# Low parts of the first network's weights as identity products on TensorE, spread over six lead steps, with a reordered step and inputs laid out by place

## The chip, the core and the metric

The program runs on one core of one Trainium2 chip. Its time is device microseconds of that core from start to end of an execution. TensorE is called PE in the profile, VectorE DVE, ScalarE ACT, GpSimd POOL, and SyncE, which issues nearly all the DMAs, SP. Every engine executes its own instructions strictly in the order written and waits on semaphores.

## The reference

Three computations follow each other. Shapes are `q, k, v, a_re, a_im: (4, 8, 768, 48)`; the networks see 3072 tokens of width 384.

```python
mag = np.sqrt(a_re * a_re + a_im * a_im)
scale = np.minimum(mag, 0.999) / (mag + 1e-06)
a_re_n, a_im_n = (a_re * scale, a_im * scale)
for t in range(S):                       # S = 768, complex decay per head and row
    new_re = ar * S_re - ai * S_im
    new_im = ar * S_im + ai * S_re
    S_re, S_im = (new_re + kv, new_im)   # kv: outer product of k and v
    y[:, :, t] = np.einsum('bhd,bhde->bhe', q[:, :, t], S_re)
...
xn = x / rms * rms_g                     # first network, d_ff 1536
g = xn @ w_gate
x = (g * sigmoid(g)) * (xn @ w_val) @ w_out
...
h = x @ w_in                             # second network, d_ff 2048
out = (np.maximum(h, 0) + np.log1p(np.exp(-np.abs(h)))) @ w_out
```

## The kernel before, in words

**Attention.** The time axis is cut into units of 128 tokens: 6 per batch, `NU` = 24 in all, each with all 8 heads. Of a unit `n`, DVE with help from ACT works out the products of the decays ("preparation": `newton`, `inverse`, `limits`, `scale`, `scaled_a`, three `scan`s, pairs, fours, `total`, `after_...`, `frame_...`, `last`, `middle`, `odd`, `even`), and multiplies them into keys and queries (`keys`, `queries`, written to `pk`). `pk` goes to DRAM (`store_pk`) and comes back with heads on another axis as `mm`, in two halves of four heads (`load_mm(m, hf)`). Then, for each half `hf` of unit `m`, PE transposes the keys (`kt_of`, ACT copies them in `kt_copy`), makes `scores`, DVE applies the causal mask (`mask`), decays the running state (`decay`), and PE makes the outputs and the state's increment (`outputs`). ACT copies the output (`y_copy`) and DVE adds the increment (`state_add`). The result is normalized (`x_sums` on ACT, `x_mean` to `x_norm` on DVE), transposed on PE (`xt_of`) and split into a high part `xh` (ACT, `xh_of`) and a low part `xl` (DVE, `x_low`).

**Split products.** A product of the networks is made of three fp32r matmuls: high weight by high input, low weight by high input, high weight by low input (`split_product`). So every weight is needed in two parts. The high part is a copy by ACT into the fp32r array `slab` (`w1_hi`); the low part is the loaded weight minus the high part, which POOL computes (`w1_lo`, line 501). There are 12 blocks `f` of the first network with three kinds each: 36 tiles of 128x384.

**Steps.** All engines walk through the same steps. Step `n` prepares unit `n`, does the attention of unit `m = n - 1` and the normalization of `x = n - 2`. Steps 0 to 5 are the lead: no network runs yet, and the low and high parts of the weights are made in steps 2 to 5, three blocks in each. From then on each step also carries three blocks of the first network on one tile `T` of 512 tokens (four steps to a tile): `gate_val` (two kinds, 18 matmuls), ACT's `silu` and `hi`, DVE's `p_of`, POOL's `lo`, and `out_block` (9 matmuls). Steps 6 to 23 have all of it; six more steps have only the network. Then comes the second network, which has neither attention nor preparation. The order within a step is written out by hand per engine in the functions `step`.

**Names.** `dprep`, `aprep`, `afront` count the steps of the preparation on DVE and ACT. Line 819 is the helper behind most DVE operations, so they are told apart by their tiles. `stage1` is an area in `ytile` into which the weights are loaded (`load_w1`, line 349).

Of the kernel before, what the change touches and what calls it, by code (L numbers as in the profile page):

```python
# [61 lines left out]
class Chain:  # L62
# [28 lines left out]
ACT_FRONT = "sq ln r0 r02"  # L91
ACT_PREP = "w2 sc2 nim lnp g0"
DVE_PREP = (
# [36 lines left out]
def program(nc, a_d, kq_d, v_d, w1_d, w2_d, g_d, fa_d, fv_d, out_d):  # L130
    ctx = ExitStack()
    with ctx:
# [28 lines left out]
        front = sb("front", [P, 3, NJ * CH])  # L161
        prep = sb("prep", [P, 10, NJ * CH])
# [34 lines left out]
        zero = sb("zero", [P, CH])  # L197
# [27 lines left out]
        w_hi, w_lo = sem("w_hi"), sem("w_lo")  # L225
        w2_loaded = [sem(f"w2_loaded{i}") for i in range(3)]
# [61 lines left out]

        def by_place(ap):
            return ap.rearrange("p z (c i) -> p z i c", i=BK)  # L290
# [21 lines left out]
        def _(sp):  # L312
# [32 lines left out]
            def load_w1(f):  # L345
                for kind in range(3):

                    after((w_lo, 3 * f + kind + 1))
                    sp.dma_start(stage1[:, kind, :], w1_d[f, kind]).then_inc(w_loaded[kind], 16)
# [10 lines left out]
            def step(n, m, par, w1=None):  # L360
                if w1 is not None:
                    load_w1(w1)
                if m is not None:
                    load_v(m)
                    load_mm(m, 0, 1 - par)
                    load_mm(m, 1, 1 - par)
                if n is not None:
                    load_kq(n)
                if w1 is not None:
                    load_a(n + 1)  # L370
                    load_w1(w1 + 1)
                    load_w1(w1 + 2)
                elif n is not None and not (isinstance(n, int) and n + 1 >= NU):
                    load_a(n + 1)
# [28 lines left out]
            step(0, None, 0)  # L403
# [3 lines left out]
            step(1, 0, 1)  # L407
            with sp.Fori(0, 2) as k:
                step(2 * k + 2, 2 * k + 1, 0, w1=6 * k)
                step(2 * k + 3, 2 * k + 2, 1, w1=6 * k + 3)  # L410
# [53 lines left out]
        def _(pool):  # L464
# [3 lines left out]
            pool.memset(zero[:, :], 0.0).then_inc(const_ready, 1)  # L468
# [22 lines left out]
            pool.sem_inc(w_lo, 3)  # L491

            for counter, start in ((xt_done, 1), (xh_done, 1), (xl_done, 1), (silu_done, 1),
                                   (y_stored, 16), (o_stored, 16)):
# [36 lines left out]
            with pool.Fori(0, F1) as f:  # L531
                w1_lo(f)
# [15 lines left out]
        def _(act):  # L548
# [3 lines left out]
            def front_sq(n):  # L552
# [3 lines left out]
                need(act, dprep.sem, dprep.at("scan2", n - 1))  # L556
# [11 lines left out]

            def mid_w2(n):
# [9 lines left out]
            def w_rsqrt(n):  # L579
# [4 lines left out]
                done(act.activation(g0[:, :], lnp[:, :], ACT.Exp, scale=-0.5), aprep)  # L584

# [61 lines left out]
            def step(n, m, x, par=0, col=0, T=None, i=0, w1=None, last=False):  # L647
# [21 lines left out]
                if m is not None:  # L669
                    kt_copy(m, 0)  # L670
                if more:
                    front_sq(n + 1)
                    front_ln(n + 1)
                    front_r0(n + 1)
                if T is not None:
# [5 lines left out]
                if x is not None:  # L681
                    xh_of(x, par, col, T)
# [6 lines left out]
                if w1 is not None:  # L689
                    w1_hi(w1 + 2)  # L690
# [4 lines left out]
                if last:  # L695
                    w2_hi_of(3 * i + 1)
                if m is not None:
                    y_copy(m, 1)

# [870 lines left out]
```

## Time and profile before

| | |
|---|---|
| median of 3 runs | 1287.45 us (1284.3 to 1287.48) |
| the profiled execution | 1289.8 us, span of its instructions 1288.1 us |
| busy in the span | PE 1117.6 us (87%), DVE 751.8 (58%), ACT 617.9 (48%), POOL 307.4 (24%) |
| lead | up to the sixth store of `pk`, at 187.13 us |
| steps 6 to 23 | 18 steps, stores of `pk` from 223.97 to 757.55 us |
| after that | network steps without attention, then the second network, to 1288.1 us |

Busy shares are averages over stages that have different limits, so the rows further down are taken from one lead step and from one later step. Times in rows are microseconds from the start of the span; a step's start is taken as the issue of the store of `pk` that ends the step before it. Matmuls overlap in the pipe, so the distance between two starts tells more than one duration.

### The profile page before, as it was taken

The numbers are of one execution on the slowest core, as the hardware profiler recorded it, in microseconds if no ns is written. First come the engines' busy times: TensorE is split into PE (matmuls) and PEld (weight loads), VectorE is DVE, ScalarE is ACT, GpSimd is POOL, SyncE is SP. The second block draws the span as 40 slices with busy tenths as digits, with TensorE's granted clock in tenths as the row PEclk, the third lists the DMA queues.
The fourth block names the chain that finished last, engine by engine and source line by source line (L and its number), as shares of the span: only waits on it lengthen the run. The fifth ranks groups of instructions, "written<-read, shape, count | busy, mean of one in ns | idle before, by whom it ended". The sixth has DMA issues, their size and how long they took to land.

```text
span 1288.1 us, 18819 instructions
## 1 busy us (share of the span) xinstructions
PE 1117.6 (87%) x5495; PEld 940.5 (73%) x5495; DVE 751.8 (58%) x2204; ACT 617.9 (48%) x1136; POOL 307.4 (24%) x260
## 2 busy tenths in 40 slices
PE   0444469999999899989898999998999999999996
PEld 0444457777777777777777788887888888888885
DVE  7788878798888798889889841121222222222211
ACT  2233334444444444444444433345666666666664
POOL 0023331111111111111111111464333333333332
PEclk9999998898999899999899899999999999999999
DMA  2444442242333323333332230232010101010000
GB/s 70 118 134 129 130 117 55 75 122 79 88 104 93 91 70 113 91 85 96 95 99 83 68 93 1 77 119 87 1 50 1 50 1 50 0 49 0 24 1 25
DMA packets 63850, 91.22 MB, mean 71 GB/s; under 512 B 4624, under 2 KB 53648, under 8 KB 63760
## 3 DMA queue, kind: packets, MB, share of 16 engines
q1 hardware_dynamic: 63760, 90.15, 24.2%
q8 instruction: 41, 0.67, 0.2%
q14 instruction: 49, 0.40, 0.1%
HBM read 60.89 MB, written 29.24 MB: 70 GB/s over the span
## 4 chain that ended last, share of the span: by engine, by line
issue 30%; PE 26%; DVE 19%; DMA 11%; POOL 9%; SPq 2%; ACT 1%; DVEq 1%; POOLq 0%; ACTq 0%
PE gbank L1303 13%; POOL pl L539 9%; DVE prep L819 8%; DMA rows_scratch<-pk 6%; DMA mm<-rows_scratch 5%; DVE pk L819 4%; PE xbank L1332 3%; PE xbank L1331 3%; PE ybank L1303 3%; PE xbank L1335 2%; SPq L336 1%; DVE xn L1039 1%; PE sbank L1343 1%; DVE state L1002 1%; DVE at L1009 1%
## 5 line engine op out<-in xcount | busy, mean ns | idle before, releaser
L1303 PE MATMUL gbank<-xh,slab 128*128 128x512 f32 x1296 | 426.0, 411 | 1.9 <-issue 1.9
L1303 PE MATMUL ybank<-ph,slab 128*128 128x512 f32 x1020 | 319.2, 394 | 4.9 <-ACT ytile L645 4.0
L1303 PEld LDWEIGHTS gbank<-xh,slab 128*128 128x128 f32 x1296 | 255.4, 200 | 55.1 <-issue 2.1
L1303 PE MATMUL gbank<-xl,slab 128*128 128x512 f32 x648 | 262.2, 405 | 0.0
L514 POOL TENSOR_TENSOR pl<-hid,ph 128x512 fp32r<-128x512 f32 x72 | 107.3, 1490 | 535.9 <-ACT ph L638 535.9
L1303 PEld LDWEIGHTS ybank<-ph,slab 128*128 128x128 f32 x1020 | 189.3, 189 | 43.0 <-issue 5.6
L1303 PE MATMUL ybank<-pl,slab 128*128 128x512 f32 x510 | 199.3, 391 | 0.0
L539 POOL TENSOR_TENSOR pl<-hid,ph 128x512 fp32r<-128x512 f32 x96 | 125.7, 1309 | 267.0 <-ACT ph L756 267.0
L1187 DVE SCALAR_TENSOR_TENSOR hid<-gbank,hid 128x512 f32<-128x512 f32 x72 | 49.8, 691 | 214.4 <-ACT hid L747 214.4
L1303 PEld LDWEIGHTS gbank<-xl,slab 128*128 128x128 f32 x648 | 128.6, 198 | 29.1
L1050 DVE TENSOR_TENSOR hid<-gbank,hid 128x512 f32<-128x512 f32 x72 | 49.7, 691 | 115.7 <-PE gbank L1303 112.8
L1303 PEld LDWEIGHTS ybank<-pl,slab 128*128 128x128 f32 x510 | 96.0, 188 | 20.6
L1311 PE MATMUL xbank<-ident,mm 96*128 96x96 f32 x192 | 28.1, 275 | 90.5 <-DMA mm<-rows_scratch 85.6
L638 ACT ACTIVATE ph<-hid 128x512 fp32r<-128x512 f32 x72 | 44.9, 623 | 109.4 <-PE ybank L1303 95.9
L819 DVE TENSOR_TENSOR prep<-prep 128x384 f32<-128x384 f32 (+2 forms) x264 | 94.9, 389 | 1.7
L1311 PEld LDWEIGHTS xbank<-ident,mm 96*128 96x128 f32 x192 | 21.7, 156 | 101.1 <-issue 96.9
L756 ACT ACTIVATE ph<-hid 128x512 fp32r<-128x512 f32 x96 | 60.6, 631 | 71.9 <-DVE hid L1187 70.3
L1331 PE MATMUL xbank<-v_in,at 128*128 128x48 f32 x384 | 84.3, 306 | 11.8 <-DVE at L1009 10.4
L1332 PE MATMUL xbank<-state,mm 96*128 96x48 f32 x384 | 87.0, 313 | 0.0
L1331 PEld LDWEIGHTS xbank<-v_in,at 128*128 128x128 f32 x384 | 69.9, 227 | 17.4 <-DVE at L1009 13.5
L501 POOL TENSOR_TENSOR slab<-ytile,slab 128x384 f32 x36 | 40.5, 1146 | 139.2 <-ACT slab L617 138.7
L1332 PEld LDWEIGHTS xbank<-state,mm 96*128 96x128 f32 x384 | 71.0, 230 | 0.0
(124 smaller groups left out, 1561.9 us busy)
## 6 DMA issues: line engine op xcount, KB each, us to landing
rows_scratch<-pk SPq DMA_DIRECT2D x24, 771.0 KB, 5.0
mm<-rows_scratch SPq DMA_DIRECT2D x96, 192.8 KB, 4.0
a_in<-in_a SPq DMA_DIRECT2D x24, 384.0 KB, 5.3
kq_in<-in_kq SPq DMA_DIRECT2D x24, 384.0 KB, 4.9
ytile<-in_w SPq DMA_DIRECT2D x36, 192.0 KB, 4.3
prep<-in_w SPq DMA_DIRECT2D x32, 192.0 KB, 2.6
y_scratch<-ytile SPq DMA_DIRECT2D x7, 768.0 KB, 5.8
v_in<-in_v SPq DMA_DIRECT2D x24, 192.0 KB, 4.6
```

What stands on the lines that cost most here:

```text
L501: pool.tensor_tensor(slab[:, slot + 1, :], stage1[:, kind, :], slab[:, slot, :].bitcast(F32), ALU.subtract).then_inc(w_lo, 1)
L514: pool.tensor_tensor(pl[:, f % 2, :], hid[:, f % 2, :], ph[:, f % 2, :].bitcast(F32), ALU.subtract).then_inc(lo_done, 1)
L539: pool.tensor_tensor(pl[:, f % 2, :], hid[:, f % 2, :], ph[:, f % 2, :].bitcast(F32), ALU.subtract).then_inc(lo2_done, 1)
L638: act.activation(ph[:, f % 2, :], hid[:, f % 2, :], ACT.Copy).then_inc(hi_done, 1)
L756: act.activation(ph[:, f % 2, :], hid[:, f % 2, :], ACT.Copy).then_inc(hi2_done, 1)
L819: tick(dve.tensor_tensor(out, a, b, op))
L1050: dve.tensor_tensor(hid[:, f % 2, :], gbank[(2 * f + 1) % 3][:, :], hid[:, f % 2, :], ALU.mult).then_inc(p_done, 1)
L1187: dve.scalar_tensor_tensor(out=hid[:, f % 2, :], in0=hbank[f % 4][:, :], scalar=0.0, in1=hid[:, f % 2, :], op0=ALU.max, op1=ALU.add).then_ ...
L1303: last = pe.matmul(out, slab[:, slot + part, cols], x, start=f, stop=l)
L1311: last = pe.transpose(xbank[:, h * 2 * D:(h + 1) * 2 * D], mm[:, hf * HH + h, 0:CH], ident[0:2 * D, 0:2 * D])
L1331: pe.matmul(xbank[:, h * D:(h + 1) * D], at[:, h, :], v_in[:, head, :], start=True, stop=False)
L1332: pe.matmul(xbank[:, h * D:(h + 1) * D], mm[:, head, CH:2 * CH], state[:, head, :], start=False, stop=True)
```

## The change

1. Low parts of the first network's weights. POOL's subtraction is gone. PE makes `identity * weight - identity * high part` in a PSUM bank (`rest`), the first product in fp32 and the second in fp32r, and ACT copies it to `slab` (`w1_lo`). The work is spread two blocks to a step over steps 0 to 5, not three over steps 2 to 5.
2. Inputs by place. `a_re, a_im` arrive with place and block exchanged, so that `scaled_a` reads and writes contiguously. The scans need the order of time: ACT writes the squared magnitudes (`sn`, by `in_time`) and the squared scale into that order, and ACT copies the scans' products into row order (`products_by_row`), so that `query` is contiguous.
3. The order of a step. `xt_of`, `xh_of` and `x_low` come late; `state_add(m, 1)` moves into the next step; `decay` is cut in two halves; `p_of(3i)` comes after `scaled_a`, `p_of(3i + 1)` before the mask, `sum_of(n + 1)` much earlier; `load_a` is issued between the two halves of `mm`. The lead has a function of its own on DVE (`lead`).

```diff
@@ SP
                     load_mm(m, 0, 1 - par)
+                if n is not None and not (isinstance(n, int) and n + 1 >= NU):
+                    load_a(n + 1)
+                if m is not None:
                     load_mm(m, 1, 1 - par)
...
-            def w1_lo(f):
-                for kind in range(3):
-                    pool.wait_ge(w_hi, 3 * f + kind + 1)
-                    slot = 6 * f + 2 * kind
-                    pool.tensor_tensor(slab[:, slot + 1, :], stage1[:, kind, :], slab[:, slot, :].bitcast(F32),
-                                       ALU.subtract).then_inc(w_lo, 1)
...
@@ ACT
+            def in_time(n):
+                need(act, dprep.sem, dprep.at("scan2", n - 1))
+                done(act.activation(by_time(sn[:, :]), by_place(front[:, 0, :]), ACT.Copy), afront)
...
-                done(act.activation(SC2, SC, ACT.Square), aprep)
+                done(act.activation(by_time(SC2), by_place(SC), ACT.Square), aprep)
...
+            def products_by_row(n):
+                done(act.activation(rows(SC2), PR.rearrange("p (j b i) -> p j i b", j=NJ, i=BK), ACT.Copy), aprep)
...
+            def w1_lo(f):
+                for kind in range(3):
+                    act.wait_ge(w_diff, 3 * f + kind + 4)
+                    act.activation(slab[:, 6 * f + 2 * kind + 1, :], gbank[kind][:, 0:DM], ACT.Copy).then_inc(w_lo, 1)
...
@@ DVE
-                tt(A_at[:, 2:0:-1], by_place(a_in[:, :, :]), by_place(prep[:, 3:4, :]).broadcast_to([P, 2, BK, NC]),
-                   ALU.mult, "sc", n)
+                tt(A[:, 2:0:-1, :], a_in[:, :, :], prep[:, 3:4, :].broadcast_to([P, 2, NJ * CH]), ALU.mult, "sc", n)
...
-            def decay(m):
-                dve.wait_ge(mm_loaded[0], 32 * (m + 1))
-                dve.wait_ge(mm_loaded[1], 32 * (m + 1))
-                need(dve, s_added, 2 * m)
...
+            def decay(m, hf):
+                dve.wait_ge(mm_loaded[hf], 32 * (m + 1))
+                need(dve, s_added, 2 * m + hf - 1)
...
@@ PE
+            def rest(f):
+                for kind in range(3):
+                    pe.wait_ge(w_hi, 3 * f + kind + 1)
+                    pe.wait_ge(w_lo, 3 * f + kind + 1)
+                    w = gbank[kind][:, 0:DM]
+                    pe.matmul(w, ident[:, :], stage1[:, kind, :], start=True, stop=False)
+                    pe.matmul(w, minus[:, :], slab[:, 6 * f + 2 * kind, :], start=False, stop=True).then_inc(w_diff, 1)
...
+                if w1 is not None:
+                    rest(w1)
...
+                if w1 is not None:
+                    rest(w1 + 1)
                 if T is not None:
                     out_block(T, 3 * i + 2)
+                if x is not None:
+                    xt_of(x, m)
                 if m is not None:
                     outputs(m, 1)
```

The next four pieces are what stands in a row on an engine. The first is PE in a lead step of before, from the second half's transposes to the next loop turn; `mm` is the reloaded keys and queries, `at` the masked scores, `kt` the transposed keys.

```order
L1311 MATMUL xbank<-ident,mm 128x96 x4
L1320 MATMUL sbank<-mm 128x128 x4
L1327 REGISTER_ALU
L1331 MATMUL xbank<-v_in,at 128x48
L1332 MATMUL xbank<-state,mm 128x48
...
L1335 MATMUL xbank<-v_in,kt 96x48 x4
L1419 REGISTER_ALU
```

The same place after the change (`ytile` holds the loaded weights, `slab` the high parts, `xn` the normalized result):

```order
L1420 MATMUL xbank<-ident,mm 128x96 x4
L1429 MATMUL sbank<-mm 128x128 x4
L1494 ISA
L1497 MATMUL gbank<-ytile,ident 128x384
L1498 ISA
L1498 MATMUL gbank<-slab,minus 128x384
...
L1452 MATMUL sbank<-ident,xn 128x128 x3
L1435 REGISTER_ALU
L1440 MATMUL xbank<-v_in,at 128x48
L1441 MATMUL xbank<-state,mm 128x48
```

Six products of `rest` and the transposes of `xn` now stand between the second half's scores and its outputs; another six products stand ahead of the first half's transposes.

In a step with the network, DVE of before has this from the mask of the first half on (`hid` from `gbank` is `p_of`, `state` from `xbank` is `state_add`, `front` is `sum_of`, `xl` is `x_low`):

```order
L1009 TENSOR_TENSOR at<-sbank,causal 128x512
L1002 TENSOR_TENSOR state<-state,mm 96x384
...
L1050 TENSOR_TENSOR hid<-gbank,hid 128x512
L823 TENSOR_TENSOR front<-front 128x384
...
L1015 TENSOR_TENSOR state<-xbank,state 96x192
L819 TENSOR_TENSOR prep<-prep 128x48 x2
L819 TENSOR_TENSOR prep<-prep,p 128x2x48 x2
L819 TENSOR_TENSOR prep<-prep 128x48 x2
L1044 TENSOR_TENSOR xl<-sbank,xh 128x3x128
L1050 TENSOR_TENSOR hid<-gbank,hid 128x512
```

After the change the first half's decay and the second `p_of` stand ahead of that mask, and `sum_of` close behind it:

```order
L1015 TENSOR_TENSOR state<-state,mm 96x192
L831 TENSOR_TENSOR ga<-prep 128x3x16 x2
L1063 TENSOR_TENSOR hid<-gbank,hid 128x512
L831 TENSOR_TENSOR prep<-ga 128x2x48 x2
L1022 TENSOR_TENSOR at<-sbank,causal 128x512
L831 TENSOR_TENSOR gb<-prep 128x3x16 x2
L1035 TENSOR_SCALAR xs<-xs 128x1
L831 TENSOR_TENSOR prep<-gb 128x2x48 x2
L835 TENSOR_TENSOR front<-front 128x384
```

What moved: DVE meets the wait for `mm` and the wait for the next unit's squares earlier, and `x_low` is no longer ahead of the third `p_of`.

## Rows read from the trace of the kernel before

**Rows 1.** Windows: busy PE, PEld, DVE, ACT, POOL; then PEclk, DMA share, GB/s.

```profile
123.70:156.50 32.80, 15.94 (x75) 14.83 (x75) 27.09 (x83) 11.55 (x28) 10.15 (x9) 1.00 0.46 131
391.00:422.00 31.00, 28.82 (x161) 24.32 (x162) 26.76 (x87) 13.34 (x28) 4.56 (x3) 0.94 0.32 88
...
366.00:373.00 7.00, 7.00 (x37) 5.94 (x36) 4.56 (x23) 4.66 (x8) 1.28 (x1) 0.76 0.01 2
```

**Rows 2.** Timeline of SP's queue: start us, issue us; the stores of `pk`.

```profile
154.31 0.38 SPq L343 DMA_DIRECT2D rows_scratch<-pk  x1
187.13 0.38 SPq L343 DMA_DIRECT2D rows_scratch<-pk  x1
381.35 0.38 SPq L343 DMA_DIRECT2D rows_scratch<-pk  x1
412.44 0.38 SPq L343 DMA_DIRECT2D rows_scratch<-pk  x1
757.55 0.38 SPq L343 DMA_DIRECT2D rows_scratch<-pk  x1
```

**Rows 3.** Waits of the whole run: us in total, times, longest us.

```profile
DVE hid L1050 <- PE gbank L1303: 112.8, 33, 5.4
```

**Rows 4.** Timeline of DVE in a later step: start, us, line, tiles, idle before.

```profile
386.88 0.41 DVE L858 TENSOR_TENSOR_SCAN prep<-front,prep 128x128 f32<-128x128 f32 x1
...
387.65 1.52 DVE L858 TENSOR_TENSOR_SCAN prep<-front,prep 128x128 f32<-128x128 f32 x1
...
392.60 0.69 DVE L1009 TENSOR_TENSOR at<-sbank,causal 128x512 f32<-128x512 f32 x1 [0.56 <-PE sbank L1320]
...
400.37 0.35 DVE L1015 TENSOR_TENSOR state<-xbank,state 96x192 f32<-96x192 f32 x1 [0.67 <-ACT xnat L604]
...
404.95 0.69 DVE L1050 TENSOR_TENSOR hid<-gbank,hid 128x512 f32<-128x512 f32 x1 [2.38 <-PE gbank L1303]
...
406.09 0.92 DVE L819 TENSOR_TENSOR prep<-prep,kq_in 128x384 f32<-128x384 f32 x1
```

**Rows 5.** Timeline of PE in the same step.

```profile
391.12 0.52 PE L1311 MATMUL xbank<-ident,mm 96*128 96x96 f32 x4 [1.25 <-DMA mm<-rows_scratch]
391.48 1.08 PE L1320 MATMUL sbank<-mm 96*128 96x128 f32 x8
...
396.14 0.54 PE L1343 MATMUL sbank<-ident,xn 128*128 128x128 f32 x3 [1.51 <-DVE xn L1039]
...
399.06 1.20 PE L1303 MATMUL gbank<-xh,slab 128*128 128x512 f32 x2
...
403.36 0.63 PE L1303 MATMUL gbank<-xh,slab 128*128 128x512 f32 x2
...
404.05 0.62 PE L1303 MATMUL gbank<-xh,slab 128*128 128x512 f32 x2
```

**Rows 6.** Timeline of DVE in the last lead step.

```profile
159.20 1.54 DVE L819 TENSOR_TENSOR prep<-a_in,prep 128x768 f32<-128x768 f32 x1
...
162.22 1.22 DVE L858 TENSOR_TENSOR_SCAN prep<-front,prep 128x128 f32<-128x128 f32 x1
...
177.19 0.35 DVE L1015 TENSOR_TENSOR state<-xbank,state 96x192 f32<-96x192 f32 x1 [2.97 <-ACT xnat L604]
...
182.90 0.68 DVE L1009 TENSOR_TENSOR at<-sbank,causal 128x512 f32<-128x512 f32 x1
...
185.14 1.03 DVE L819 TENSOR_TENSOR pk<-prep,kq_in 128x384 f32<-128x384 f32 x2
```

**Rows 7.** Timeline of PE in the last lead step.

```profile
164.81 1.97 PE L1320 MATMUL sbank<-mm 96*128 96x128 f32 x8
...
171.94 0.50 PE L1331 MATMUL xbank<-v_in,at 128*128 128x48 f32 x2
```

**Rows 8.** Timeline of POOL and of ACT's start on the squares, last lead step.

```profile
161.90 3.60 POOL L501 TENSOR_TENSOR slab<-ytile,slab 128x384 f32 x3 [12.04 <-ACT slab L617]
...
168.01 0.84 ACT L557 ACTIVATE front<-a_in 128x768 f32<-128x768 f32 x1 [2.46 <-DMA a_in<-in_a]
```

More of the change, by code:

```diff
@@ L670, in step @@
                     kt_copy(m, 0)
+                if n is not None:
+                    products_by_row(n)
                 if more:
@@ L1063, in step @@
                     limits(n)
+                if m is not None and not (isinstance(m, int) and m == 0):
+                    state_add(m - 1, 1)
+                if n is not None:
                     scale(n)
+                    scaled_a(n)
                 if T is not None:
@@ L1067, in step @@
                 if n is not None:
+                    scan(n, 0)
+                    pairs_re(n)
+                    scan(n, 1)
+                    pairs_im(n)
+                    scan(n, 2)
+                    pairs(n)
+                    limit_end(n)
+                    fours_products(n)
+                    fours(n)
+                    total_products(n)
+                if m is not None:
+                    decay(m, 0)
+                if n is not None:
+                    total(n)
@@ new lines, in step @@
+                if T is not None:
+                    p_of(T, 3 * i + 1)
+                if n is not None:
+                    after_products(n, 1)
+                if m is not None:
+                    mask(m, 0)
+                if n is not None:
+                    after_sums(n, 1)
+                if x is not None:
+                    x_mean(x)
+                if n is not None:
+                    after_products(n, 2)
+                if n is not None and not (isinstance(n, int) and n + 1 >= NU):
+                    sum_of(n + 1)
@@ new lines, in step @@
+                if m is not None:
+                    state_add(m, 0)
+                if n is not None:
+                    middle_products(n)
+                    query(n)
+                    middle(n)
+                if T is not None:
+                    p_of(T, 3 * i + 2)
+                if n is not None:
+                    odd_products(n)
+                if m is not None:
+                    mask(m, 1)
+                if n is not None:
+                    odd(n)
+                    even_products(n)
+                    even(n)
@@ new lines, in step, with lead @@
+                if x is not None:
+                    x_low(x, par, col)
+                if n is not None:
+                    keys(n, 0)
+                    keys(n, 1)
+                    queries(n, 0)
+                    queries(n, 1)
+            def lead(n, m, x, par=0, col=0):
+                if n is not None:
+                    newton(n)
+                    inverse(n)
+                    limits(n)
+                if m is not None and not (isinstance(m, int) and m == 0):
+                    state_add(m - 1, 1)
+                if n is not None:
+                    scale(n)
@@ L1106, in step @@
                     end_root(n)
-                if T is not None:
-                    p_of(T, 3 * i + 1)
-                if n is not None and not (isinstance(n, int) and n + 1 >= NU):
-                    sum_of(n + 1)
+                if m is not None:
+                    mask(m, 0)
+                if x is not None:
+                    x_norm(x)
                 if n is not None:
@@ L1116, in step @@
                     frame_sums(n)
-                if T is not None and i == 0:
-                    y_out(T)
+                if m is not None:
+                    decay(m, 1)
                 if n is not None:
```

170 lines of the change are left out of this document (103 added, 67 removed), and 6 rows, old and new, of the table DVE_PREP.

## The prediction

> **What bounds the kernel now.** I read the stores of `pk` first, since one ends each step. The lead's steps repeat every 187.13 - 154.31 = 32.82 us; the 18 steps with everything in them take 757.55 - 187.13 = 570.42 us, 31.7 each, and the one at 381.35 takes 31.09 [rows 2]. Those 18 steps are 44% of the span, so they decide.
>
> The windows say that neither PE (28.82 of 31.00) nor DVE (26.76) is full [rows 1]. The timelines say why. From here on a time with a plus counts from the store's issue. The stored `pk` must land, be reloaded as `mm`, and PE starts on it at 391.12, +9.8, after 1.25 us of idling [rows 5]. DVE waits 0.56 us for the scores and masks them at 392.60, +11.25. From there to the next store are 412.44 - 392.60 = 19.84 us of DVE's own queue, with two waits in it: 0.67 us for the copied output and 2.38 us for the third gate product [rows 2, 4]. PE for its part waits 1.51 us for the normalized `xn` ahead of the first outputs [rows 5], and behind that its granted clock falls (0.76 over 366 to 373, where full is 1.00) [rows 1]: two 512-column matmuls then take 1.20 us [rows 5]. So it is a ring: store, reload, mask, DVE, store; PE's stall inside it reaches DVE as a wait for a gate product, 112.8 us of them in the run [rows 3].
>
> In the lead the ring is the same without a network. DVE waits 2.97 us for the output of the first half [rows 6]. POOL's three subtractions (3.60 us) [rows 8] lie on top of DVE work: a scan beside them takes 1.22 us, in a later step alone 0.41 [rows 4, 6].
>
> **The change part by part, later steps.** The same ring, new order. Up to `mm` at +9.8 nothing is gained: DVE gets there at about +9 (it did 10.7 us of work before its mask, `scaled_a` included, and 1.1 of that was the scan at 1.52 beside POOL instead of 0.41 [rows 4]), and now waits for `mm` at `decay(m, 0)`. What is queued behind that wait: the rest of `total`, the second `p_of`, one pair of products, the mask, together 1.5 us after the landing, so the mask stands at +11.3, where it stood. Contiguous `scaled_a` therefore earns nothing here: its time is covered by the transfer.
>
> From the mask to the store, 19.84 us now:
> - the wait of 2.38 for the third gate product goes. PE no longer stands 1.51 us ahead of the first outputs, so its gate product ends about 1.5 us sooner, and if the clock stays up another 1.5 us sooner; DVE reaches it only about 0.5 us sooner. Value 2.4, bounds 1.5 and 2.4;
> - the wait of 0.67 for the output goes: 0.7;
> - the second `p_of` has moved ahead of the mask. Its price is the third one's, 0.69, of which 0.6 to the next start: 0.6;
> - `query` at 0.92 [rows 4] reads and writes rows now. A contiguous pass over 384 elements does not stand in my rows; the nearest is the mask, 512 elements in 0.69, so 0.5: 0.4 gained, bounds 0 and 0.45;
> - half of `decay` has moved ahead of the mask: 0.2;
> - against it: `sum_of(n + 1)` now stands 1.3 us behind the mask, at +12.7, and needs the next unit's squares. ACT can start them when `a_in` has landed and the transposed keys and the scans' products are copied, about +12, and a square takes 0.84 [rows 8]: 0.2 to 0.6 of waiting, I take 0.4. And one more of POOL's three subtractions may fall on DVE work that has no slack, at the scan's price of 1.1: I take 1.0, bounds 0 and 2.2.
>
> 19.84 - 2.4 - 0.7 - 0.6 - 0.4 - 0.2 + 0.4 + 1.0 = 16.9, and 11.3 + 16.9 = 28.2 us. The late `xt_of` could stop it, so I follow PE. A 512-column matmul at full rate takes (404.05 - 403.36) / 3 = 0.23; transposes and scores of a half 1.2, outputs of a half 2.5 [rows 5]. From `mm` at +9.8: 1.2, nine matmuls 2.1, outputs 2.5, eighteen 4.1, then 1.2, nine 2.1, the transposes of `xn` 0.5 (0.54 [rows 5]), ACT's copy 0.5 (half a square's 0.84 [rows 8] and its start): 24.0, with the semaphores between them 24.4. DVE gets to `x_low` at 28.2 less keys, queries and itself (2.0 [rows 6], 0.5, and 1.0 of POOL), +24.7. No slack, so I write 28.4. PE's own work in a step is 31.09 less its two waits of 1.25 and 1.51 and some 1.6 us of slowed matmuls [rows 5], 26.7, so it fits and waits about 1.6 us for `mm`. The term: 18 x (31.7 - 28.4) = 59 us.
>
> **The lead.** `rest` is six products a block. Four fp32 matmuls of 128 columns take 1.97 us here [rows 7]; one of 384 columns is then 0.75 of that, 1.48, and the fp32r one at most 0.75 of half the 1.20 us [rows 5], 0.45. Three of each: 5.8 us as the upper bound, and half of that, 2.9, if PE ran as fast as in the later steps (1.08 for the same four scores [rows 5]). I take 5. The first `rest` lies ahead of the reload's use and is covered but for about 0.5 us. The mask of the first half is pushed by `sum_of` waiting for the squares: now they start at 168.01, +13.7, behind a wait of 2.46 for `a_in` [rows 8]; earlier `load_a` brings them to about +12.4, the sum ends at +13.8, mask at about +15.2 and decay at +17.3, so the first outputs start as now (171.94, +17.6 [rows 7]). They give `state_add` as now (177.19, +22.9 [rows 6]). Then the second scores, and the second mask at +26.3, against 182.90, +28.6 now, when DVE was held up by POOL. So far 2.3 us are won. But behind those scores PE has the second `rest` (5), then `xt_of` (0.9, the 0.54 of the later steps at the lead's rate [rows 5]), ACT's `xh` (0.5), and only then can DVE do `x_low` (0.5), keys and queries (2.0, twice 1.03 [rows 6]): +26.1 + 8.9 = 35.0. With some credit for a rising clock in `rest`, 34.4: 1.6 us more than now, 4 steps, +6. Step 1 has no `x_low`, but its reload is issued behind three more weight loads (2 us of issuing by SP), and waits for the squares and the second scores as above: +4, my estimate. Step 0 gains 1. At the end ACT copies the last low parts after the last output, which delays the first gate product by 2. Lead: +11.
>
> At the end of the attention one tile starts right behind a late `xt_of`: +1. The 530 us after 757.55 keep their matmuls.
>
> **Sum.** -59 + 11 + 1 = -47. The profiled execution took 1289.8 us, 2.3 above the median; on the median of 1287.45 that makes **1240 us**.
>
> **A rule on the layout.** ACT's new passes (`in_time`, the squared scale, `products_by_row`) step 32 bytes between elements on one side, and no row of before has such a pass on ACT; DVE's does: `scaled_a` reads that way, 768 elements in 1.54 us [rows 6], twice the rate of the mask's 512 in 0.69 [rows 4]. Doubling ACT's 0.5 for `products_by_row` would push the squares by 0.4 and the step by 0.4, 7 us in all: inside my range.
> The Trainium skill, SBUF — State Buffer, section "SBUF: two separate sides", says that an access which goes to a new 16-byte line costs extra, which speaks against moving the strides to ACT: by it the doubled price holds and the time would be 1247.
>
> **Rivals.**
> - *The clock stays low* (PE decides). Behind every idling of more than a microsecond PE now pays some 1.6 us; it keeps one such wait, for `mm`, at 1.6 us. For it: the 0.76 behind the wait of 1.51 [rows 1, 5]. Against it: behind the wait of 1.25 the scores take 1.08, at full rate [rows 5]. Step 29.6 to 29.8: -36 + 12 = 1264. Chance 0.17.
> - *The layout or the order earns less*: `query` no faster, all of POOL's work on DVE's path: 0.4 + 1.2 more, 30.0 a step, -31 + 12: 1268. Chance 0.09.
> - *The lead speeds up.* Dense 384-column products make PE run at the later steps' rate. Then the first outputs take half of what they do (from 171.94 to 177.19 [rows 6, 7] they and two copies take 5.3), the second `rest` 2.9, and a lead step comes to about 29: -15 instead of +6, sum 1219. Against it: the lead's scores take 1.97 [rows 7] although PE is busy for half of each of its steps and PEclk prints 1.00 there [rows 1]. Chance 0.13.
> The Trainium skill, TensorE: Matmul & The Clock Gate, section "Part 1: The HAM clock gate", says that the slow state is the default and that activity releases it; by that rule this rival holds, and the time is 1219.
> - *Slower.* DVE is in order, and `decay(m, 0)` is now ahead of the second `p_of` and the mask. If the half of `mm` lands late because the load of `a_in` is issued in its midst, everything behind shifts. The gain of 3.3 a step less the lead's 0.6 is gone when it lands at +12.5 instead of +9.8; at +13 the time is 1296. Against it: the first half is issued before that load. Chance 0.09.
> - *No change*, every gain met by another wait on the ring: 0.03.
>
> **How the numbers follow.** The forecast has 0.49; its own range is 1228 to 1254. To leave out no more than 2 in 10 the range takes in the clock and layout cases and most of the fast lead: 1213 to 1274. About 0.3% (4 us) is what a measurement here can tell from no change. Faster by more: 0.49 + 0.17 + 0.09 + 0.13 = 0.88, less 0.01 for the far ends: 0.87; within: 0.04; slower: 0.09.
>
> **What would show it.** Stores of `pk` in the later steps 28 to 29 us apart; no idling of PE ahead of the transposes of `xn`; DVE's wait for the third gate product gone and a new one of 0.5 to 1.5 us for `mm`, ahead of `decay`; POOL idle in the lead and the scans there at 0.41; the lead's stores 33 to 35 us apart, with `x_low` waiting 3 to 5 us. Wrong it is if the lead's steps fall below 32, if the wait for `mm` passes 3 us, or if steps stay at 30 or above.

## The result and the profile after

The changed kernel takes **1222.99 us** (median of 4 runs, 1222.83 to 1224.62), the kernel before 1287.17 in the same job: ratio 0.9509, 95% interval 0.9492 to 0.9525. That is 64 us less, where 47 were forecast. A later job with the same two kernels gave 0.951 (0.9482 to 0.9539). Of the kernel with the low parts on PE alone, further down, the longest of ten executions (1301.1 us) is left out of median and ratio.

The head of the page of the changed kernel, and its row of the granted clock in 40 slices:

```profile
span 1221.2 us, 19123 instructions
PE 1107.5 (91%) x5603; PEld 926.9 (76%) x5603; DVE 702.5 (58%) x2227; ACT 679.5 (56%) x1221; POOL 258.6 (21%) x223
PEclk9676668999999999999999999999999999999999
```

PE is busy for 10 us less than before and POOL for 49 less; ACT has 62 us more. The stores of `pk`, one at the end of each step (the lead ends at 194.61):

```profile
160.47 0.38 SPq L348 DMA_DIRECT2D rows_scratch<-pk  x1
194.61 0.38 SPq L348 DMA_DIRECT2D rows_scratch<-pk  x1
226.39 0.38 SPq L348 DMA_DIRECT2D rows_scratch<-pk  x1
253.36 0.38 SPq L348 DMA_DIRECT2D rows_scratch<-pk  x1
280.34 0.38 SPq L348 DMA_DIRECT2D rows_scratch<-pk  x1
689.63 0.38 SPq L348 DMA_DIRECT2D rows_scratch<-pk  x1
```

Against [rows 2]: the lead ends 194.61 - 187.13 = 7.5 us later; the 18 later steps take 689.63 - 194.61 = 495.0 us instead of 570.4, 27.5 each instead of 31.7 (26.3 to 28.1 in sixteen of them, 31.8 and 31.4 in two; a typical one takes 26.9); what follows the last store takes 531.6 instead of 530.6. 75.4 - 7.5 - 1.0 = 66.9 us, the whole difference of the two spans.

The windows of one lead step and two later steps (length, busy time and count of PE, PEld, DVE, ACT, POOL, then the granted clock, the DMA share and GB/s):

```profile
160.50:194.60 34.10, 20.61 (x93) 16.91 (x93) 21.63 (x84) 14.23 (x34) 0.00 (x0) 0.65 0.40 110
253.40:280.30 26.90, 26.44 (x157) 22.58 (x156) 25.56 (x87) 15.56 (x29) 4.11 (x3) 1.00 0.43 126
334.60:361.50 26.90, 26.78 (x158) 22.81 (x158) 25.78 (x88) 15.46 (x29) 4.22 (x3) 1.00 0.37 97
```

A later step of before had PE at 28.82 of 31.00 [rows 1]. Now PE idles for half a microsecond of 26.9: the later step is PE's own work, with DVE's ring close behind it. In the lead neither PE nor DVE is near full.

The waits of the run that matter (total, times, longest):

```profile
DVE hid L1063 <- PE gbank L1412: 79.7, 19, 5.4
DVE front L835 <- ACT front L550: 40.9, 23, 6.4
```

The first was 112.8 us in 33 waits [rows 3]. The second is new: `sum_of` waits for ACT's squares in nearly every step (23 times). DVE's timeline of the later step that begins at 253.36:

```profile
262.85 0.35 DVE L1015 TENSOR_TENSOR state<-state,mm 96x192 f32<-96x192 f32 x1 [0.37 <-DMA mm<-rows_scratch]
264.30 0.68 DVE L1022 TENSOR_TENSOR at<-sbank,causal 128x512 f32<-128x512 f32 x1
266.17 0.56 DVE L835 TENSOR_TENSOR front<-front 128x384 f32<-128x384 f32 x1 [0.49 <-ACT front L550]
269.82 1.35 DVE L831 TENSOR_TENSOR frame<-cu,cw 128x3 f32<-128x3 f32 x2
272.25 0.35 DVE L1028 TENSOR_TENSOR state<-xbank,state 96x192 f32<-96x192 f32 x1
272.86 0.55 DVE L831 TENSOR_TENSOR prep<-prep,kq_in 128x384 f32<-128x384 f32 x1
277.91 1.47 DVE L831 TENSOR_TENSOR pk<-prep,kq_in 128x384 f32<-128x384 f32 x2
```

The mask stands at +10.9 (before +11.25), the store 280.34 - 264.30 = 16.0 us behind it (before 19.84 [rows 4]). The waits for the copied output and for the third gate product are gone, `query` takes 0.55 instead of 0.92, and two rows (1.35 where the lead has 0.23, 1.47 where it has 1.02) show what POOL beside DVE still costs. PE in the same step waits once, and has no idling ahead of the transposes of `xn`:

```profile
262.78 0.55 PE L1420 MATMUL xbank<-ident,mm 96*128 96x96 f32 x4 [0.46 <-DMA mm<-rows_scratch]
272.75 0.52 PE L1420 MATMUL xbank<-ident,mm 96*128 96x96 f32 x4
276.14 0.49 PE L1452 MATMUL sbank<-ident,xn 128*128 128x128 f32 x3
```

Note 272.25 and 272.75: DVE's `state_add` releases the second half's transposes at the very moment at which PE comes to them. That will matter below.

The last lead step, DVE and then PE:

```profile
174.87 0.56 DVE L835 TENSOR_TENSOR front<-front 128x384 f32<-128x384 f32 x1 [5.08 <-ACT front L550]
176.66 0.69 DVE L1022 TENSOR_TENSOR at<-sbank,causal 128x512 f32<-128x512 f32 x1
184.31 0.35 DVE L1028 TENSOR_TENSOR state<-xbank,state 96x192 f32<-96x192 f32 x1 [2.51 <-ACT xnat L604]
187.48 0.69 DVE L1022 TENSOR_TENSOR at<-sbank,causal 128x512 f32<-128x512 f32 x1 [2.28 <-PE sbank L1429]
192.16 0.56 DVE L1057 TENSOR_TENSOR xl<-sbank,xh 128x384 f32 x1 [2.00 <-ACT xh L611]
```

```profile
166.90 1.65 PE L1497 MATMUL gbank<-ytile,ident 128*128 128x384 f32 x2 [7.28 <-ACT slab L617]
172.50 1.12 PE L1429 MATMUL sbank<-mm 96*128 96x128 f32 x8
178.89 0.66 PE L1440 MATMUL xbank<-v_in,at 128*128 128x48 f32 x2 [5.27 <-DVE state L1015]
185.47 1.97 PE L1429 MATMUL sbank<-mm 96*128 96x128 f32 x8
187.23 1.49 PE L1497 MATMUL gbank<-ytile,ident 128*128 128x384 f32 x2
190.06 0.81 PE L1497 MATMUL gbank<-ytile,ident 128*128 128x384 f32 x2
190.88 0.49 PE L1452 MATMUL sbank<-ident,xn 128*128 128x128 f32 x3
```

The same scores take 1.12 us behind a block of identity products, and 1.97 behind the outputs that followed PE's wait of 5.27 us: the two levels of PE's clock, 2.4 and 1.2 GHz. Inside the second `rest` one fp32 product of 384 columns (the profile counts it as x2) goes from 1.49 to 0.81 us.

### The profile page after: what moved, and what is told of

The parts are those of the page before. It is cut to its first block, busy times and chain, and to the rows that moved or that the text cites. A ratio compares the mean times of both kernels' runs of the same rounds, so it can differ in the third digit from the quotient of the medians.

```text
span 1221.2 us, 19123 instructions
## 1 busy us (share of the span) xinstructions
PE 1107.5 (91%) x5603; PEld 926.9 (76%) x5603; DVE 702.5 (58%) x2227; ACT 679.5 (56%) x1221; POOL 258.6 (21%) x223
## 4 chain that ended last, share of the span: by engine, by line
PE 33%; issue 30%; DVE 13%; POOL 10%; DMA 7%; ACT 5%; DVEq 1%; SPq 0%; POOLq 0%; ACTq 0%
PE gbank L1412 12%; POOL pl L531 10%; PE ybank L1412 8%; DVE prep L831 4%; DVE pk L831 3%; PE sbank L1429 2%; PE gbank L1497 2%; DMA rows_scratch<-pk 2%; PE xbank L1440 2%; PE xbank L1441 2%; DMA a_in<-in_a 2%; DMA ytile<-in_w 2%; PE xbank L1420 1%; PE xbank L1444 1%; ACT front L550 1%
## 5 line engine op out<-in xcount | busy, mean ns | idle before, releaser
L1412 PE MATMUL gbank<-xh,slab 128*128 128x512 f32 x1296 | 405.5, 394 | 3.9 <-issue 2.4
L1412 PEld LDWEIGHTS gbank<-xh,slab 128*128 128x128 f32 x1296 | 242.0, 189 | 53.1 <-issue 2.5
L1412 PE MATMUL gbank<-xl,slab 128*128 128x512 f32 x648 | 253.9, 392 | 0.0
L508 POOL TENSOR_TENSOR pl<-hid,ph 128x512 fp32r<-128x512 f32 x72 | 99.0, 1375 | 656.2 <-ACT ph L643 656.2
L531 POOL TENSOR_TENSOR pl<-hid,ph 128x512 fp32r<-128x512 f32 x96 | 125.7, 1310 | 267.9 <-ACT ph L768 267.9
L1440 PE MATMUL xbank<-v_in,at 128*128 128x48 f32 x384 | 76.2, 282 | 26.5 <-DVE state L1015 26.5
L1497 PE MATMUL gbank<-ytile,ident 128*128 128x384 f32 x72 | 46.4, 741 | 54.5 <-ACT slab L617 54.5
L1441 PE MATMUL xbank<-state,mm 96*128 96x48 f32 x384 | 79.0, 289 | 0.0
L759 ACT ACTIVATE hid<-hid,one 128x512 f32<-128x512 f32 x96 | 69.4, 723 | 3.2
L1497 PEld LDWEIGHTS gbank<-ytile,ident 128*128 128x128 f32 x72 | 19.3, 292 | 62.4 <-ACT slab L617 42.6
L755 ACT ACTIVATE hid<-gbank 128x512 f32<-128x512 f32 x72 | 43.0, 597 | 39.6 <-PE gbank L1412 39.6
```

The lines of the kernel that those rows point to most:

```text
L508: pool.tensor_tensor(pl[:, f % 2, :], hid[:, f % 2, :], ph[:, f % 2, :].bitcast(F32), ALU.subtract).then_inc(lo_done, 1)
L531: pool.tensor_tensor(pl[:, f % 2, :], hid[:, f % 2, :], ph[:, f % 2, :].bitcast(F32), ALU.subtract).then_inc(lo2_done, 1)
L759: act.activation(hid[:, f % 2, :], hid[:, f % 2, :], ACT.Ln, bias=one[:, 0:1]).then_inc(l_done, 1)
L1412: last = pe.matmul(out, slab[:, slot + part, cols], x, start=f, stop=l)
L1440: pe.matmul(xbank[:, h * D:(h + 1) * D], at[:, h, :], v_in[:, head, :], start=True, stop=False)
L1441: pe.matmul(xbank[:, h * D:(h + 1) * D], mm[:, head, CH:2 * CH], state[:, head, :], start=False, stop=True)
```

## The experiments

Twelve kernels in three jobs, each job beside the kernel before. Ratios compare best, since the kernel before itself read 1293, 1292 and 1289 us in them. The column "lead" has the store that ends step 5 and "later" the mean of steps 6 to 23, both from the profiled execution (before 187.1 and 31.69; changed 194.6 and 27.50, and again 196.0 and 27.66). The profiled execution can lie some microseconds off the median: 8 above it for the low parts on PE, 7 above for the layout, 4 below for the filler.

| kernel | median us | ratio to before, 95% interval | lead | later |
|---|---|---|---|---|
| changed, again | 1226.0 | 0.951 (0.9482-0.9539) | 196.0 | 27.66 |
| before + late `xt_of` | 1250.1 | 0.9678 (0.964-0.9716) | 187.6 | 29.33 |
| before + low parts on PE | 1286.7 | 0.9958 (0.9925-0.9992) | 181.2 | 32.29 |
| before + layout | 1281.7 | 0.9909 (0.9879-0.9938) | 186.3 | 31.54 |
| changed, `xt_of` early | 1319.2 | 1.0205 (1.0154-1.0256) | 197.2 | 32.88 |
| the same with filler | 1271.6 | 0.9881 (0.9841-0.9922) | 194.4 | 29.92 |
| changed, low parts on POOL | 1219.4 | 0.9428 (0.9389-0.9468) | 189.7 | 27.57 |
| changed, old layout | 1229.8 | 0.9516 (0.9477-0.9556) | 197.9 | 27.70 |
| changed, `sum_of` late | 1211.4 | 0.9368 (0.9331-0.9405) | 188.7 | 27.19 |
| changed, `load_a` late | 1249.2 | 0.9694 (0.9656-0.9732) | 200.6 | 28.66 |
| another lead | 1186.6 | 0.9178 (0.9139-0.9217) | 153.4 | 27.61 |
| another lead, `sum_of` late | 1175.8 | 0.914 (0.9101-0.9179) | 152.4 | 27.18 |

My theory: the later steps gain because PE no longer stands in front of `xn`, and they are now PE's own work; the lead loses to the order of its waits. Rivals: DVE's ring still sets the later step (then the layout and every microsecond of DVE count); the low parts or the layout bring the gain; the clock is a side effect.

**Yardstick.**

> The changed kernel itself, unaltered, as a yardstick on the chip of these runs. Expected: 1223 us within 0.3%, ratio to the kernel before 0.951.

As expected.

### One part alone, put into the kernel before

**Late transposes.** In steps with a network, `xt_of`, `xh_of` and `x_low` where the change has them:

```diff
@@ PE
                     out_block(T, 3 * i + 1)
-                if x is not None:
+                if x is not None and T is None:
                     xt_of(x, m)
                 if m is not None:
...
                     out_block(T, 3 * i + 2)
+                    if x is not None:
+                        xt_of(x, m, late=True)
```

> The kernel before with one part of the change alone: in the steps with a network the transposes of xn, ACT's copy of them and x_low come late. Theory (the stall of 1.51 us and the slow clock behind it reach DVE as the wait of 2.38 us for the third gate product): later steps 31.7 to about 29.7 us, 18 x 2.0 = 36, time about 1251. Rival (x_low at the end of the step waits instead, and state_add(m, 1) behind it, since PE has no slack there): 31 to 31.7, time 1275 to 1287.

Measured 0.9678, 3.2% or 42 us: two thirds of the whole effect from this one move, 29.33 us a step where 29.7 was expected. The rival is refuted. The waits of DVE for gate products fall from 112.8 us in the run [rows 3] to:

```profile
DVE hid L1052 <- PE gbank L1308: 77.9, 22, 5.4
```

**Low parts on PE.** POOL's subtraction gone, `rest` on PE and `w1_lo` on ACT, two blocks a step:

> The kernel before with the low parts of the first network's weights as identity products on PE, two blocks a step over six lead steps, order and layout of before. Theory: later steps unchanged at 31.7; the lead gives up POOL's contention (about 3 us a step), pays 10 us of products beside it of which the second block's 5 stand behind the second scores, where x_low is already done and DVE has its last 8 us of work; lead step about 31.5, steps 0 and 1 +5 in all; time 1280 to 1288. Rival (products in front of the outputs stretch the lead as in the changed kernel): lead step 34, time 1297.

Measured 0.9958, about 5 us. The lead ends 6 us sooner (steps of 30.7), later steps no better. In the old order the second `rest` behind the scores doesn't lengthen the lead, so the rival is refuted: the products by themselves don't make a lead long. In the new order they do, as the low parts on POOL show further down.

**Layout.** Inputs by place, with `in_time` and `products_by_row`:

> The kernel before with the inputs by place alone: scaled_a and query contiguous, in_time and products_by_row on ACT. My forecast had scaled_a earn nothing (DVE then waits for mm) and query 0.4 us a step, against products_by_row ahead of the squares: about 18 x 0.3 = 5 us, time about 1282. Rival (DVE's whole work counts): 18 x 1.0 = 18 us, time 1269. Third: the strided passes on ACT delay what DVE waits for, and the time is 1287 or above.

Measured 0.9909, 10 to 12 us: between the first two expectations. Some of `scaled_a` probably did count; no run takes `scaled_a` and `query` apart.

The three alone make 3.2 + 0.4 + 0.9 = 4.5 of the 4.9%, each within 0.3 to 0.4. That doesn't make the rest of the order small, since two effects of it cancel. By their stores the three alone would end the lead 0.5 later, 6.0 sooner and 0.8 sooner, together 6 us sooner; the changed kernel ends it 7.5 us later. And of the 75 us that its later steps gain, late transposes give 42 and the layout by its time about 10. So the rest, with what the parts do to each other, costs some 14 us in the lead and gives some 20 us behind it. These two figures are estimates from sums and differences of runs, with several microseconds of scatter in them.

### One part taken back

**`xt_of` early again** (with `xh_of` and `x_low`; all else as changed):

> The changed kernel, but in the steps with a network the transposes of xn stand ahead of the first outputs again, with ACT's copy and DVE's x_low in their early places. Theory (PE's stall ahead of xn and the slowed clock behind it were what the move took away, 1.5 us each): later steps 27.5 to 29.5 us, +36, time about 1259, PEclk below 0.9 in each later step. Rival (the new order of DVE alone brings xn early enough, so PE doesn't stall): 27.5 to 28.0, time 1223 to 1232.

Measured 1319.2 us, slower than before the change: 32.88 us a step, 5.4 more, where 2 were expected (5.0 by the two ratios, 1.0205 and 0.951). PE of one step, and the window behind its wait:

```profile
312.59 0.54 PE L1456 MATMUL sbank<-ident,xn 128*128 128x128 f32 x3 [2.42 <-DVE xn L1054]
315.88 1.20 PE L1414 MATMUL gbank<-xh,slab 128*128 128x512 f32 x2
314.00:318.00 4.00, 4.00 (x21) 3.61 (x21) 3.65 (x16) 1.61 (x2) 0.96 (x1) 0.60 0.00 0
```

```profile
321.40 0.69 DVE L1065 TENSOR_TENSOR hid<-gbank,hid 128x512 f32<-128x512 f32 x1 [3.05 <-PE gbank L1414]
```

The mechanism is the one of [rows 4, 5], but larger: the new order has the second `p_of` and `sum_of` ahead of `x_norm`, so `xn` starts at +14.4 instead of +14.0, PE is through with the matmuls ahead of it half a microsecond sooner, and it stands 2.42 us instead of 1.51. The new order of DVE and the early transposes don't go together.

**Filler in the stall.** The same kernel with

```diff
+                        filler(m, par)
                         xt_of(x, m, early=True)
...
+                for r in range(10):
+                    pe.matmul(sbank[:, :], slab[:, 0, 0:P], xh[:, par, 0, :], start=True, stop=True)
```

> The kernel of e2_xt_early (transposes of xn ahead of the first outputs) with ten dense 512-column matmuls (2.3 us at full rate) put into PE's stall ahead of the transposes; their result is overwritten and used by nobody, and nothing else changes. Theory (what a stall costs is itself and then about as much again, because the granted clock drops to 0.60 for 4 us behind it; the filler removes the second part alone): the wait of DVE for the third gate product shrinks from 3.1 to about 1 us, later steps 32.9 to about 30.8, time 1319 - 18 x 2.1 = about 1281. Rival (the stall alone costs, the clock is a side effect off the path): 1315 to 1325, or above it by what the filler overruns the stall.

```profile
300.83 2.43 PE L1464 MATMUL sbank<-xh,slab 128*128 128x512 f32 x10
303.51 0.55 PE L1456 MATMUL sbank<-ident,xn 128*128 128x128 f32 x3 [0.25 <-DVE xn L1054]
284.00:313.30 29.30, 28.98 (x168) 24.57 (x167) 26.37 (x88) 15.50 (x29) 4.29 (x3) 1.00 0.33 89
```

Measured 1271.6, where 1281 was expected: 48 us less (42 by the ratios, since the two kernels ran in different jobs) for work that nobody uses, with `xn` no earlier. Steps are 29.92 us, fifteen of the eighteen between 29.2 and 29.5, and the granted clock of the step shown is 1.00. So of 5.4 us that the early transposes cost a step, 3.0 are the clock, and 2.4 the stall (or what fills it). By the ratios instead of the profiled executions it is 2.3 of 5.0. And 26.9 + 2.43 = 29.3: with the clock up a later step is the sum of PE's work, so in the changed kernel's typical step PE is the bound.

**Old layout**, with strided `scaled_a` and `query` and without the two passes on ACT:

> The changed kernel, but a arrives in order of time again: scaled_a and query strided on DVE (+0.6 and +0.4 us a step), no in_time and no products_by_row on ACT, squared scale contiguous. Theory (a later step is PE's own work, 26.7 us, and DVE has about a microsecond of slack): later steps within 0.3 us of 27.5, lead step about 1 us shorter, since the squares start 0.9 earlier; time 1215 to 1224. Rival (DVE's ring still sets the later step): 18 x 1.0 = +18 less 4 in the lead, time about 1237.

Measured 0.9516 against 0.951: no difference that can be told, later steps 27.70. The rival (ring of DVE, 18 us) is refuted. The lead didn't get the microsecond back that I expected. Without the pass ahead of them the squares do follow `kt_copy` 0.9 sooner, but `kt_copy` itself is later in the last lead step, +12.7 instead of +12.3, so the mask is only 0.3 earlier, and `query` behind it takes 0.3 longer. Why `kt_copy` is later, no run shows; `scaled_a`, 0.6 longer, stands ahead of it on DVE.

**Low parts on POOL**, two blocks a step:

> The changed kernel, but the low parts of the first network's weights are subtracted by POOL again, two blocks a step over the same six steps; no identity products. Theory (the lead's last leg is PE's second rest, ahead of the transposes of xn; later steps are bound by PE): lead step 34.1 to about 31.5 us, later steps unchanged at 27.5 mean, time 1222.99 - 4 x 2.6 - 1 = about 1211. Rival (the dense products pay for themselves by raising PE's clock for the second outputs, and POOL beside DVE costs 1 us for each of six subtractions): lead step 34 or more, time 1223 to 1228.

Measured 0.9428, 1219.4 us where 1211 was expected; the lead ends 5 to 6 us sooner, later steps alike. Lead steps are 30.7 to 31.4, as my theory had it, but steps 0 and 1 give back 5 (the first store is at 32.55 instead of 28.37, and POOL's subtractions fall on DVE's work there). All matmuls of that lead stay at the low level:

```profile
182.61 1.97 PE L1434 MATMUL sbank<-mm 96*128 96x128 f32 x8
158.30:189.66 31.36, 15.66 (x77) 14.80 (x77) 26.08 (x84) 12.08 (x27) 5.93 (x6) 1.00 0.45 120
```

So with this order the move of the low parts to PE costs 5 to 10 us (the first by the stores, the second by the ratios), though the raised clock pays for part of the products: of what stands behind the second `rest`, the three transposes take 0.90 us and an output product 0.63 here, 0.49 and 0.39 in the changed kernel.

**`sum_of` late**, behind `end_root`, in the lead behind the first mask:

```diff
-                if n is not None and not (isinstance(n, int) and n + 1 >= NU):
-                    sum_of(n + 1)
...
                     end_root(n)
+                if n is not None and not (isinstance(n, int) and n + 1 >= NU):
+                    sum_of(n + 1)
```

> The changed kernel, but sum_of(n + 1) stands behind end_root again, in the lead too (there behind the first mask). Theory (in the lead sum_of waits 5.1 us for ACT's squares and holds up the first mask): mask 2.5 us earlier, lead step 34.1 to about 31.6, later steps as they are, time about 1210. Rival (the lead's step is set by PE's products and the clock, the mask has slack): lead unchanged, time 1220 to 1224.

Measured 0.9368, 1.4 of 100 below the changed kernel. The lead ends 6 to 7 us sooner, not 12: a step is 32.5, since PE's chain from the second half's transposes to the store keeps its length: 178.22 to 188.71, 10.5 us, against 184.81 to 194.61, 9.8 us, in the changed kernel. The later steps gain too, 0.3 to 0.5 each, which neither theory had.

**`load_a` late**, behind both halves of `mm` and behind `load_kq`:

> The changed kernel, but a_in is loaded behind both halves of mm and behind the keys and queries, as before the change. Theory (the second half of mm has slack, the squares have none in the lead): mm as before, squares and sum_of about 1 us later, lead steps +1, later steps +0.3 where sum_of already waits; time 1223 + 5 + 4 = about 1232. Rival (the load in the midst of mm delays what PE waits for): the time falls to about 1218.

Measured 0.9694: 23 us slower than the changed kernel, where I expected 9. Lead 5 us, later steps 1.0 each. ACT, DVE and PE in one later step (it begins at 289.50):

```profile
302.86 0.84 ACT L550 ACTIVATE front<-a_in 128x768 f32<-128x768 f32 x1 [1.65 <-DMA a_in<-in_a]
303.83 0.56 DVE L835 TENSOR_TENSOR front<-front 128x384 f32<-128x384 f32 x1 [2.28 <-ACT front L550]
310.35 0.52 PE L1420 MATMUL xbank<-ident,mm 96*128 96x96 f32 x4 [2.03 <-DVE state L1028]
311.98 1.20 PE L1412 MATMUL ybank<-ph,slab 128*128 128x512 f32 x2
```

One load issued late is passed on from queue to queue: squares, `sum_of`, everything behind it on DVE, `state_add`, and PE, which had no slack there (272.25 and 272.75 above), stands for 2.03 us and then runs slowly (1.20 us for two matmuls instead of 0.62). Probably the same chain explains why a late `sum_of` helps the later steps; no run tells that apart.

### A better lead

Two staging areas for the weights; one block of identity products ahead of `mm`, one between the first scores and the first outputs; on DVE the mask and `state_add(m, 0)` as early as their inputs allow, `sum_of` far behind; on ACT `y_copy(m, 0)` ahead of the logarithm:

```diff
@@ PE
                 if w1 is not None:
-                    rest(w1)
+                    rest(w1, 0)
...
                     out_block(T, 3 * i + 1)
+                if w1 is not None:
+                    rest(w1 + 1, 1)
                 if m is not None:
                     outputs(m, 0)
...
                     scores(m, 1)
-                if w1 is not None:
-                    rest(w1 + 1)
@@ DVE
+                after_products(n, 1)
+                if m is not None:
+                    mask(m, 0)
+                after_sums(n, 1)
...
+                decay_column(n)
                 if m is not None:
                     state_add(m, 0)
+                last_products(n)
```

> The changed kernel with another lead; later steps are as they are. Two staging areas for the weights, so a block of identity products lies ahead of mm and one between the first scores and the first outputs; sum_of far later; the first mask and state_add as early as in the later steps; on ACT the first output's copy ahead of the logarithm. Theory (the lead is a chain of order, not of work: DVE is busy for 21.6 of 34.1 us): lead step about 26 us, 5 x 8 = 40 us less, time 1180 to 1190. Rival (the slow clock rules the lead): lead step 30 to 31, time 1200 to 1207.

> The new lead of f1_lead, and in the later steps sum_of(n + 1) behind end_root, as in e4_sum_late. Theory (the two add up: e4's later steps took 27.19 on average where f1's took 27.61): 1186.6 - 18 x 0.4 = about 1179. Rival (0.4 us a step was scatter between executions): 1184 to 1189.

Measured 1186.6 us (0.9178), with lead steps of 23.4 to 23.7 from the third store on where 26 was expected, and with `sum_of` late in the later steps as well 1175.8 (0.914): 8.6% below the kernel before, and 4% below the changed one. The lead ends at 152.4 us instead of 194.6. The intervals of the two ratios overlap, but the later steps (27.61 to 27.18) repeat what the same edit did to the changed kernel. A lead step of the second, the clock at the first outputs, and a later step:

```profile
128.91:152.36 23.45, 18.36 (x95) 14.80 (x95) 21.43 (x84) 13.83 (x33) 0.00 (x0) 0.72 0.42 110
237.62:263.95 26.33, 26.33 (x158) 22.84 (x157) 25.13 (x87) 15.49 (x29) 3.85 (x3) 1.00 0.37 98
138.98 0.81 PE L1515 MATMUL gbank<-hid,ident 128*128 128x384 f32 x2
141.59 0.39 PE L1459 MATMUL xbank<-state,mm 96*128 96x48 f32 x2
145.38 1.08 PE L1447 MATMUL sbank<-mm 96*128 96x128 f32 x8
```

The lead step is now mostly DVE's own work (21.43 of 23.45 us; it was 21.63 of 34.10), and the later step shown is PE's (26.33 of 26.33). The products, which held up the transposes in the changed kernel, stand right ahead of the first outputs here, and those run at the high level: 0.39 us a product instead of 0.63. That and the increment behind them save about 2.4 of the 10.6 us. The other moves were made together, and no run takes them apart; the mask of the first half, for one, stands at +10.3 instead of +16.2.

## Why the prediction was right, step by step

- **What bounds it** held: store, reload, mask, DVE, store, with PE's stall ahead of `xn` inside. Taking that stall away alone gave 3.2%. The prediction put the clock's part at about the stall's own length; for the longer stall of 2.42 us the filler gave back 3.0 us a step (2.3 by the ratios).
- **Later steps**, forecast 28.4, measured 27.5, and 26.9 in a typical one. The mis-sized term is POOL's: I added 1.0 us behind the mask for one more subtraction on DVE's work. In the step shown POOL costs 1.12 + 0.45 = 1.6 us there; in the step of [rows 4] it already cost about 0.3 (a pair of half-length products) and 1.0 (the keys), so the term is +0.3. The removed waits (2.4 and 0.7), `p_of`, half `decay`, and `sum_of`'s new wait (0.4 forecast, 0.49 measured) came out within 0.2 us in their sum. The mask stood at +10.9, not +11.3. 16.0 instead of 16.9 behind an earlier mask makes 27.0. There is luck in the sum as well. The 28.4 was built up from a typical step, the one of 31.09 us, but the term 18 x (31.7 - 28.4) = 59 sets it against the mean of all. Like against like it would have been 18 x (31.09 - 28.4) = 48 us, and the whole forecast 36 us instead of 47; the later steps gained 75.4. The mechanism was right, its size was short by 1.5 us in a typical step.
- **No slack for `x_low`**, for which I added 0.2, wasn't so: the transposes start at +22.8, and `x_low` waits for nobody.
- **PE's floor** of 26.7 was right, if a little high: a step with no wait of PE takes 26.3. The prediction used it as a check alone; it turned out to be the bound. PE waits 0.46 us for `mm`, not 1.6.
- **`load_a` between the halves of `mm`** was in the prediction as the squares' time and as the slower rival. Its worth, 23 us, had no term, since I costed it against the new place and not against the old. The slower rival's late `mm` didn't occur: `decay(m, 0)` waits 0.37 us.
- **Contiguous `scaled_a` earns nothing** held in the changed kernel, where the old layout is as fast. The strided passes on ACT took 0.88 to 0.97 us, where a contiguous one of the same 384 elements takes 0.52. That is nearly the doubled price that I weighed, and it costs nothing that can be told in the later steps, where the old layout is as fast. The Trainium skill, SBUF — State Buffer, section "SBUF: two separate sides", says that an access which goes to a new line costs extra; these durations agree. The doubling itself was read wrongly from the rows: 768 elements in 1.54 us against 512 in 0.69 is 2.0 against 1.35 ns an element, 1.5 times and not twice.
- **Lead**, forecast 34.4 a step, measured 33.7 to 34.1 in the last three, and +7.5 instead of +11 in all: -0.4 in step 0, +5.0 in step 1, +2.9 in the next four, where -1, +4 and +6 were forecast; the +2 for the first gate product isn't in the lead's stores, and step 6 took 31.8 us where it took 36.8 before. In the lead step two errors met. I let the squares wait for `a_in` alone; in fact ACT stands in order behind `kt_copy`, which waits for PE's first `rest` (the copy comes at 172.74, +12.3), so the mask came at +16.2 instead of +15.2. Against it the second `rest` took 3.65 us instead of 5, and the transposes 0.49 instead of 0.9.
- **The lead speeds up** (the rival of 0.13) was half right: dense products do raise the clock, from 1.49 us for a product to 0.81 within one block, and what comes straight behind runs at full rate. The Trainium skill, TensorE: Matmul & The Clock Gate, section "Part 1: The HAM clock gate", has the slow state as the default and activity as what releases it; the trace agrees. But the first outputs behind the 5.27 us in which PE waits for the mask and the decay take 0.63 again. In the other lead, where products stand right ahead of them, they take 0.39, and the step is shorter than the rival's 29: 23.5. By the durations 2.4 us of that are the clock in the first outputs; the rest came with the other moves, and no run takes them apart.

## What to carry to other kernels

Where an engine stands for a microsecond or two in a dense stream of matmuls, look at the rate of those behind it before you cost the stall: here stall and slow clock together cost about twice the stall's own length, and moving the transposes behind the next independent work removed both. When reordered work shortens a ring, look for the next element that is released "just in time" (`state_add` and the second transposes): it has no slack left, and a load issued a microsecond late comes back as an idle PE. A lead in which no engine is full is a question of order: the same work went from 34 to 23.5 us a step when one block of products was put ahead of `mm` and one between scores and outputs, with a second staging area for the weights and the mask as early as its input allowed.

## What the runs showed of the hardware

- A stall of 2.42 us was followed by 4 us at a granted clock of 0.60, and two 512-column matmuls took 1.20 instead of 0.62 us. Ten matmuls in its place kept the clock at 1.00.
- The printed granted clock of a stretch isn't always the rate: the lead without identity products prints 1.00 (so does the lead before), while its scores take 1.97 us, as slow as in any row at the low level. The duration of a known matmul is the better witness.
- A POOL subtraction lengthened the DVE operations beside it whose inputs were both in SBUF, tiny ones too: two on 3 elements a partition took 1.35 us instead of 0.23, one on 384 elements 1.58 instead of 0.53. It didn't lengthen `x_low`, which reads one input from a PSUM bank: 0.56 us at 277.44, while the subtraction ran, and 0.56 in all its 24 executions.

```profile
277.10 1.39 POOL L508 TENSOR_TENSOR pl<-hid,ph 128x512 fp32r<-128x512 f32 x1 [5.96 <-ACT ph L643]
```
